# A routed MoE kernel on one core: expert counts packed two to a word, a branch announced earlier, lower halves of rows moved from GpSimd to VectorE

### What does this kernel compute?

```python
def _moe2_ref(x, w_gate, w1, w2, capacity):
    N, D = x.shape
    E = w_gate.shape[1]
    logits = x @ w_gate
    expert_idx = np.argmax(logits, axis=1)
    logits_s = logits - logits.max(-1, keepdims=True)
    probs = np.exp(logits_s)
    probs /= probs.sum(-1, keepdims=True) + 1e-09
    gate_w = probs[np.arange(N), expert_idx]
    ...
    for i in range(N):
        e = expert_idx[i]
        if counts[e] < capacity:
            disp[e, counts[e]] = x[i]
            pos[i] = counts[e]
            counts[e] += 1
            keep[i] = True
    h = np.maximum(np.einsum('ecd,edf->ecf', disp, w1), 0.0)
    y = np.einsum('ecf,efd->ecd', h, w2)
    out = np.zeros((N, D), dtype=np.float32)
    for i in range(N):
        if keep[i]:
            out[i] = gate_w[i] * y[expert_idx[i], pos[i]]
    return out.astype(np.float32)
```

```python
    h = x @ w_in
    g = h * (1.0 / (1.0 + np.exp(-1.702 * h)))
    return (g @ w_out).astype(np.float32)
```

### What does the change do?

Two counts are written to one word, so a sequencer loads four words rather than eight, and takes each count out by a mask or a shift. VectorE makes the words by two operations rather than one. ScalarE and VectorE load all words ahead of the first expert, and none after its first stage. TensorE loads them after pairs 1, 5, 9 and 13 of the sixteen pairs of placing products, and announces expert 0's bodies after the second of the pairs rather than after the last. GpSimd makes the lower half of one row tile rather than of three; VectorE makes the second before it chooses the experts and the last two after at_slot. Each of VectorE's is one operation on 512 columns, no longer two on 256. SyncE loads the second expert's slots ahead of the first expert's token numbers.

```diff
--- before.py
+++ after.py
@@ -73,8 +73,9 @@
     WARM_FIRST, WARM_SECOND = 40, 35
     EARLY_SLOTS_AFTER = 9
     EARLY_SPLITS = STEPS - 3
-    POOL_ROWS = 3
-    COUNTS_AHEAD = 4
+    POOL_ROWS = 1
+    WORDS, PACK = E // 2, 2048
+    assert T < PACK and E % 2 == 0
     HI_STEPS = (1, 2, 4)
     LOW_STEP = 2
     ROW_STEPS = 3
@@ -216,7 +217,8 @@
         logitT = misc("logitT", [2 * E, TB * P])
         slot_idx = misc("slot_idx", [P, NT], I32)
         drop_idx = misc("drop_idx", [P, NT], I32)
-        counts = misc("counts", [P, E], I32)
+        counts = misc("counts", [P, WORDS], I32)
+        odd_counts = misc("odd_counts", [P, WORDS])
         e_gate = misc("e_gate", [P, E, SLT])
         e_token = misc("e_token", [P, E, SLT], I32)
         first_tokens = misc("first_tokens", [P, SLT, 2])
@@ -348,8 +350,9 @@
         split_in_slot = {SPLIT_AFTER + u: u for u in range(EARLY)}
         def row_low(engine, j, done):
             engine.wait_ge(s_rowhi, j + 1)
-            for x0 in range(0, DM, DM // 2):
-                part = slice(x0, x0 + DM // 2)
+            parts = 2 if j < POOL_ROWS else 1
+            for n in range(parts):
+                part = slice(n * DM // parts, (n + 1) * DM // parts)
                 last = engine.tensor_tensor(rows_lo[j][:, part], rows[:, j, part], rows_hi[j][:, part].bitcast(F32),
                                             ALU.subtract)
             last.then_inc(done, 1)
@@ -386,10 +389,11 @@
 
         tiles_of = lambda w: -(-w // P)
 
-        def load_count(engine, e):
-            if e == 0:
+        def load_counts(engine, word):
+            if word == 0:
                 engine.wait_ge(s_counts, 1)
-            return engine.value_load(counts[0:1, e:e + 1], min_val=0, max_val=T)
+            both = engine.value_load(counts[0:1, word:word + 1], min_val=0, max_val=T * (PACK + 1))
+            return [both & (PACK - 1), both >> 11]
 
         block = ctx.enter_context(nc.Block())
 
@@ -424,6 +428,7 @@
                         sp.wait_ge(s_scatter[b], 16 * TB)
                 elif e == 1:
                     sp.wait_ge(s_slots_lo, SLT)
+                    sp.wait_ge(s_scatter[NBLK - 1], 16 * TB)
                 else:
                     sp.wait_ge(s_eT, KT * e)
                     sp.wait_ge(s_etok, e)
@@ -452,7 +457,6 @@
             sp.wait_ge(s_fill, 16 * (SLOTS // P))
 
             def load_first_tokens():
-                sp.wait_ge(s_scatter[NBLK - 1], 16 * TB)
                 for j in range(SLT):
                     sp.dma_start(first_tokens[:, j, :], scratch[j * P:(j + 1) * P, DM:ROW]).then_inc(s_first_tokens, 16)
 
@@ -461,12 +465,12 @@
                 slots_after[U0 + UE * e + UE // 2 - 1] = [e]
             for u in range(unit, UNITS):
                 load_unit(u)
-                if u == U0 + RING - 1:
-                    load_first_tokens()
                 for e in slots_after.get(u, []):
                     load_slots(e)
                     if e == 0:
                         sp.dma_start(numbers[:, :], numbers_in).then_inc(s_numbers, 16)
+                    if e == 1:
+                        load_first_tokens()
 
 
         @block.gpsimd
@@ -746,9 +750,6 @@
 
             def expert(e):
                 by_count(act, f"act{e}", count[e], [PAIRED, CAP], lambda w: relus(e, w))
-                if e == 0:
-                    for n in range(COUNTS_AHEAD, E):
-                        count.append(load_count(act, n))
                 splits = split_in_output(e)
                 for u in splits[:2]:
                     split_hi(act, u)
@@ -765,7 +766,7 @@
                     split_hi(act, u)
                 full_rows(e, 0)
 
-            count = [load_count(act, n) for n in range(COUNTS_AHEAD)]
+            count = [n for word in range(WORDS) for n in load_counts(act, word)]
             for k in range(KT):
                 slots_high(0, k)
             for e in range(E):
@@ -927,12 +928,15 @@
                 link(dve.tensor_tensor(rank_of[:, :], rank_of[:, :], slot_base[:, :], ALU.add))
                 dve.tensor_tensor(slot_idx[:, tiles], rank_of[:, :], dropped[:, :], ALU.add).then_inc(s_slot, 1)
                 if b == NBLK - 1:
-                    dve.tensor_copy(counts[:, :], r_bank[0][:, TB * E:TB * E + E]).then_inc(s_counts, 1)
+                    both = r_bank[0][:, TB * E:TB * E + E].rearrange("p (w a) -> p w a", a=2)
+                    link(dve.tensor_copy(odd_counts[:, :], both[:, :, 1]))
+                    dve.scalar_tensor_tensor(counts[:, :], odd_counts[:, :], float(PACK), both[:, :, 0], ALU.mult, ALU.add)\
+                       .then_inc(s_counts, 1)
                     dve.wait_ge(s_numbers, 16)
                     for j in range(TB):
                         dve.tensor_scalar(at_slot[j][:, :], numbers[:, :], rank_of[:, j:j + 1], None, ALU.is_equal)\
                            .then_inc(s_at_slot, 1)
-                    for j in range(POOL_ROWS, TB):
+                    for j in range(POOL_ROWS + 1, TB):
                         row_low(dve, j, s_rowlo_dve)
                 else:
                     link(dve.tensor_reduce(hot_sum[:, :], onehot[:, :, :].rearrange("p t e -> p e t"), AX.X, ALU.add))
@@ -958,6 +962,7 @@
                         y_low(b, j)
                     for j in range(TB):
                         copy_logitT(b, j)
+                    row_low(dve, POOL_ROWS, s_rowlo_dve)
                 elif b < NBLK - 1 or n < 3:
                     for j in {2: (0, 1), 4: (2, 3)}.get(n, ()):
                         y_low(b, j)
@@ -1093,8 +1098,6 @@
                 splits = splits_of(e)[1 if e else 0:]
                 if e == 0:
                     take_tokens(0)
-                    for n in range(COUNTS_AHEAD, E):
-                        count.append(load_count(dve, n))
                     dve.wait_ge(s_etok, 1)
                 if e + 1 < E:
                     take_tokens(e + 1)
@@ -1109,7 +1112,7 @@
                 for u in splits[2:]:
                     split_lo(dve, u)
 
-            count = [load_count(dve, n) for n in range(COUNTS_AHEAD)]
+            count = [n for word in range(WORDS) for n in load_counts(dve, word)]
             for k in range(KT):
                 slots_low(0, k)
             for e in range(E):
@@ -1506,9 +1509,10 @@
             pairs += [(j, k) for k in range(KT) for j in (TB - 2, TB - 1)]
             for n, (j, k) in enumerate(pairs):
                 late_rows(j, k)
-                if n % 2 and len(count) < E:
-                    count.append(load_count(pe, len(count)))
-            announced = announce(0)
+                if n % 4 == 1:
+                    count += load_counts(pe, n // 4)
+                if n == 1:
+                    announced = announce(0)
             go_on(0, announced, "first", (f"expert0_{WIDTHS[0]}", WIDTHS[0]))
             for e in range(E):
                 for w in WIDTHS:
```

### Where does the old version spend its time?

How to read it: one execution, slowest core, us unless ns; L and a number is a source line. 1 busy time by engine, 2 the same in 40 slices (tenths; PEclk the granted TensorE clock), 3 DMA queues, 4 the chain that set the end, 5 groups by cost and what they waited for, 6 DMA issues and landing times.

```text
span 542.0 us, 8921 instructions
## 1 busy us (share of the span) xinstructions
PE 515.1 (95%) x3366; PEld 431.8 (80%) x3366; DVE 283.3 (52%) x546; ACT 226.7 (42%) x381; POOL 186.9 (34%) x213
## 2 busy tenths in 40 slices
PE   7979999999999999999999999879999999999992
PEld 7768887888888778888878887767998888888881
DVE  5986664545233442224556456634435477757850
ACT  2653555434232222124433435224746266756620
POOL 4864533000000002000000200504667488989941
PEclk9999999999999999999999999889999999999997
DMA  8975342496000002001222632145856387856100
GB/s 283 273 244 178 115 122 93 177 312 211 1 0 2 0 2 78 1 0 43 85 93 92 227 120 97 74 133 182 318 179 226 101 315 276 295 215 215 42 26 31
DMA packets 26411, 74.21 MB, mean 137 GB/s; under 512 B 5487, under 2 KB 5615, under 8 KB 26352
## 3 DMA queue, kind: packets, MB, share of 16 engines
q1 hardware_dynamic: 22080, 66.78, 36.9%
q0 software_dynamic: 3840, 6.32, 3.2%
q10 hardware_dynamic: 432, 0.33, 0.2%
HBM read 60.78 MB, written 18.91 MB: 147 GB/s over the span
## 4 chain that ended last, share of the span: by engine, by line
PE 87%; DVE 7%; issue 4%; ACT 1%; POOL 1%; DVEq 0%; POOLq 0%
PE bank L1172 11%; PE bank L1174 10%; PE bank L1173 10%; PE bank L1218 8%; PE bank L1220 8%; PE bank L1219 8%; PE bank L1185 5%; PE bank L1418 3%; PE bank L1420 3%; PE bank L1419 3%; PE bank L1416 2%; PE bank L1187 2%; PE bank L1384 2%; PE bank L1164 2%; PE bank L1130 1%
## 5 line engine op out<-in xcount | busy, mean ns | idle before, releaser
L343 POOL TENSOR_TENSOR w_lo<-raw,w_hi 128x256 fp32r<-128x256 f32 x100 | 86.1, 896 | 39.7 <-ACT w_hi L327 39.6
L327 ACT ACTIVATE w_hi<-raw 128x1024 fp32r<-128x1024 f32 x80 | 82.8, 1053 | 6.2 <-DMA raw<-dense_units 4.2
L594 ACT ACTIVATE g<-bank 128x512 f32<-128x512 f32 x48 | 28.6, 597 | 133.6 <-PE bank L1174 133.6
L518 POOL DMA_INDIRECT dispatched_rows<-rows,slot_idx x12 | 12.0, 998 | 208.2 <-issue 114.5
L829 DVE SCALAR_TENSOR_TENSOR g<-g,bank 128x512 f32<-128x512 f32 x48 | 32.9, 686 | 96.7 <-ACT g L594 96.7
L1172 PE MATMUL bank<-x_hi,w_hi 128*128 128x512 f32 x192 | 77.7, 405 | 0.2 <-DVE x_lo L822 0.2
L1218 PE MATMUL bank<-w_hi,g_hi 128*128 128x512 f32 x192 | 77.0, 401 | 0.0
L1220 PE MATMUL bank<-w_hi,g_lo 128*128 128x512 f32 x192 | 75.9, 395 | 0.0
L1219 PE MATMUL bank<-w_lo,g_hi 128*128 128x512 f32 x192 | 75.8, 395 | 0.0
L1174 PE MATMUL bank<-x_hi,w_lo 128*128 128x512 f32 x192 | 75.6, 394 | 0.0
L1173 PE MATMUL bank<-x_lo,w_hi 128*128 128x512 f32 x192 | 75.5, 393 | 0.0
(11 more groups left out here) (136 smaller groups left out, 950.5 us busy)
## 6 DMA issues: line engine op xcount, KB each, us to landing
raw<-expert_units SPq DMA_DIRECT2D x64, 512.0 KB, 5.1
raw<-dense_units SPq DMA_DIRECT2D x16, 512.0 KB, 5.4
tile_in<-attention_tiles SPq DMA_DIRECT2D x12, 592.0 KB, 6.9
dispatched_rows<-empty SPq DMA_DIRECT2D x24, 257.0 KB, 12.3
slot_rows<-dispatched_rows SPq DMA_DIRECT2D x24, 257.0 KB, 3.9
tile_in<-attention_tiles SPq DMA_DIRECT2D x12, 384.0 KB, 4.9
out<-rows,e_token POOLq DMA_INDIRECT x24, 4.3
mask<-masks ACTq DMA_DIRECT2D x1, 288.0 KB, 4.8
```

The costliest lines, as they stand in the source:

```text
L327: act.activation(w_hi[u % RING][:, :], raw[u % RING][:, :], ACT.Copy).then_inc(s_whi, 1)
L343: last = engine.tensor_tensor(w_lo[u % RING][:, part], raw[u % RING][:, part], w_hi[u % RING][:, part].bitcast(F32), ALU.subtract)
```

### What were the times without the change?

| what | value |
|---|---|
| median of 3 runs | 544.14 us (543.26 to 544.82) |
| the profiled execution's own time | 543.69 us |
| its span | 542.0 us |
| TensorE busy | 515.1 us (95%) |
| VectorE busy | 283.3 us (52%) |
| ScalarE busy | 226.7 us (42%) |
| GpSimd busy | 186.9 us (34%) |
| share of TensorE in the chain that ended last | 87% |

### What did the forecast say?

TensorE was taken to set the end almost everywhere, but to wait between the dense layer and the experts. Gains of 0.9 + 1.5 - 0.7 + 0.5 + 1.1 = 3.3 us, less a little for reappearing waits, gave 541.2 us (539.6 to 543.0).

### What happened to the run time?

Faster: a run takes 0.79% less time than it did.

The changed kernel takes 539.49 us (median of ten runs, 536.68 to 542.23), beside 543.89 us for the kernel before in ten runs. The ratio is 0.9921, with a 95% interval from 0.9905 to 0.9937: 4.3 us faster by the ratio, 4.4 us by the medians. The direction was right and the size too small.

A forecast was written before the change was run, and what follows sets the result against it.

The forecast's parts named there:

- the 1.5 us that announcing expert 0's branch early was to win ahead of expert 0: Between expert 0's input and its first product: 1.5 us won of at most 1.8 us, since expert 1's targets are still announced.
- The 0.7 us counted as its cost: Among the placing products: load plus announcement take some 2 us, TensorE's queue is about 1.5 us ahead, 0.7 us lost.
- the term for TensorE's four loads fewer: Between the placing products: four of TensorE's eight loads, 0.52 us each, go; only part showed as gaps, 0.5 us won.
- VectorE's chain: Choice of experts to the ranks: GpSimd's subtractions stop earlier, 1.1 us shorter less about 0.2 us for the moved subtraction, 0.9 us won.
- TensorE's wait for expert 1's e_in: TensorE waited 1.13 us for the e_in behind VectorE's count loads; those loads go, 1.1 us won.
- The sum: Over the four places between dense layer and experts: 0.9 + 1.5 - 0.7 + 0.5 + 1.1 = 3.3 us won.
- the 0.4 us taken off for waits that come back: Behind the four places, paced by TensorE: the gain should be kept, less "a little" for waits that reappear.
- less low clock as a possible addition: On TensorE after its idle time: less idle time could spare part of the low clock and add to the gain; no size.

### Why the forecast had the right side and too small a size

**The main cause of the 4.4 us** (543.89 to 539.49 us) is that the counts' loads into registers left the sequencers' way. With the counts packed two to a word, their loads moved and SyncE's loads in the new order, but the row tiles and the announcement as before, the kernel took 540.78 us against 543.57 us: 2.8 us (95% interval 1.3 to 4.1 us). On TensorE eight loads had stood between the sixteen pairs of products that place the rows, the last behind the last product; four were left, behind the second, sixth, tenth and fourteenth pair (counted from one). On VectorE four loads had stood between expert 0 and expert 1. With only those moved ahead in the kernel before, the two groups of transposes that prepare expert 1's input moved from 4.03 to 2.74 us apart, and the kernel took 542.52 us against 544.11 us. In the changed kernel this and 0.28 us behind it are 1.57 us. The rest of the gain came with the row tiles, and the early announcement gave part of it back.

**The step that failed** is the 1.5 us that announcing expert 0's branch early was to win ahead of expert 0. In the changed kernel it wins nothing there: at full clock the way from the last product that places the rows to expert 0's first product was 3.08 us with the announcement early and 2.62 us with it late. The 0.7 us counted as its cost was about right (the placing products took 6.67 us instead of 5.87 us), so that a net gain of 0.8 us became a loss of 1.24 us. The opposite error stands in the term for TensorE's four loads fewer, 0.5 us, which are worth 2.5 us with the announcement late. The forecast also added the two terms as if they didn't touch each other, and the runs show that they do. All kernels of this table have the row tiles as in the changed kernel; "way" is the time from the first placing product to expert 0's first product in one profiled execution.

| counts, announcement | total, us | ratio to before | way, us |
|---|---|---|---|
| eight words, late | 541.09 | 0.994 | 11.20 |
| eight words, early | 539.41 | 0.9928 | 10.31 |
| four words, late | 537.84 and 538.1 | 0.9879 and 0.9892 | 8.49 and 8.63 |
| four words, early | 539.49 and 540.41 | 0.9921 and 0.9929 | 9.56 and 9.75 |

With eight words the early announcement shortened the way by 0.9 us, and with the announcement early the four loads were worth only 0.6 to 0.8 us, and nothing that shows in the total. With four words the early announcement lengthened the way by some 1.1 us. These differences are good to some tenths, for the stretches of lower clock differ between the executions. Why the two parts act on each other isn't shown.

**VectorE's chain: forecast 0.9 us, measured 1.12 us.** The mechanism was right. While GpSimd subtracted, VectorE's three 128x32 operations with two inputs in SBUF took 0.61, 0.44 and 0.65 us, and without it 0.18 to 0.19 us. A reduction with one input took 0.19 us in the midst of it. The Trainium skill's page "SBUF — State Buffer", section "SBUF: two separate sides", says that a VectorE operation with two SBUF inputs and a GpSimd operation that reads SBUF take one shared pair of ports as an exclusive lock, so that the loser waits. The trace agrees: operations with two inputs were slowed, and the one with a single input was not. With this part alone the kernel took 543.15 us against 544.11 us. Beside the moved loads it was worth more: with the announcement late, 540.78 us without it and 537.84 and 538.1 us with it. Why the parts don't add isn't isolated; the mean granted clock was 0.983 without it and 0.987 to 0.989 with it.

**The announcement: forecast 1.5 us won and 0.7 us lost, measured a loss of 1.24 us with four words.** The forecast charged the 1.8 us between expert 0's inputs and its first product almost wholly to the announcement, which stood there, although a count load and the branch stood there too. The changed kernel with the announcement put back behind the placing products took 537.84 and, in a second run, 538.1 us, below the changed kernel's 539.49 and 540.41 us. The intervals of these ratios touch or overlap slightly, so it is the trace that carries the point. There, with the clock full over the whole stretch, the way from the choice of experts to expert 0 took 12.47 us with the early announcement and 11.23 us with the late one. Early, it stalls TensorE for 0.94 us behind the second pair; at the lower clock it was 0.39 us. The idle time before expert 0 stayed: 2.75 us early and 2.28 us late at full clock, of which 1.6 and 1.2 us lay behind the last input's arrival. That the idle time fell from 2.92 us in the kernel before to 1.76 us in the changed one looked like the announcement's gain; with the announcement late and the same stretch of lower clock it was 1.22 us.

**TensorE's loads: forecast 0.5 us, measured 2.5 us in the trace and 3.0 us in the total, with the announcement late.** The two kernels of this comparison differ only in eight words or four and took 541.09 and 538.1 us. The forecast looked at the gaps before single products in the trace before, and took most loads as hidden by the queue. The gaps shown were not the cost. Compared at full clock, the placing products took 7.87 us with eight loads and 5.87 us with four, and the last load, which stood behind the last product, went as well: from the choice of experts to expert 0's first product 13.73 us against 11.23 us. Part of the 3.0 us may be the lower clock, which in the profiled pair fell in expert 0's first stage (up to its first output product) with eight words (9.93 us) and ahead of it with four (7.43 us). The Trainium skill's page "DMA: Bandwidth & Descriptors", section "Latency and other measured facts", gives a floor of about 600 ns for a tensor_load. The trace differs: the loads here took 0.27 to 0.82 us, with medians of 0.27 to 0.54 us by engine and kernel, so the measurement decides.

**TensorE's wait for expert 1's e_in (its input), behind VectorE's late loads: forecast 1.1 us, measured 1.57 us.** The mechanism was right. The forecast took the 1.13 us of the wait, and not the 0.16 us more between the two groups of transposes and the 0.28 us at the start of expert 1.

**The sum.** From the choice of experts to expert 0 the forecast had 1.5 - 0.7 + 0.5 = 1.3 us. At full clock the two parts together give 1.26 us (13.73 to 12.47 us), 2.50 won by the loads and 1.24 lost by the announcement in this order. That the net agrees is partly luck. The profiled pair of before and after showed 1.88 us there (14.16 to 12.28 us), both with a stretch of lower clock; the 0.6 us between the two figures isn't explained. What is left of the shortfall, 2.9 us forecast and 4.3 us in the profiles, is 0.6 us in that stretch, 0.5 us at the wait for e_in and 0.2 us in VectorE's chain, and of the 0.4 us taken off for waits that come back, only 0.26 us came. A net that is nearly right says nothing of its terms: the forecast called the early announcement a gain of 0.8 us, and in the changed kernel it costs 0.9 to 1.2 us in the traces. The forecast also named less low clock as a possible addition and gave it no number: over all runs the mean granted clock was 0.984 to 0.985 before and 0.988 to 0.989 after, though in the two profiled executions it was the same.

### What carries over to other kernels?

Register loads among short products can cost more than the gaps beside them show: here eight rather than four among 32 products made these 2.0 us longer. Count the loads that stand between the value's arrival and the branch, pack small values into one word, and move the loads that an engine needs later to where it waits anyway. Moving control work off the end of a stage to its middle isn't free: it can stall the engine there and gain nothing at the end, so that part is to be timed by itself, and with the other parts in place: it shortened the way to expert 0 with eight loads and lengthened it with four. Before putting an operation on GpSimd in the shadow of VectorE's chain, look whether VectorE's short two-input operations get longer; here each took 0.44 to 0.65 us rather than 0.19 us.

### What did the runs show that had not been expected?

**What the lower clock costs depends on where it falls.** In the profiles of the kernel before and of the changed kernel TensorE's clock fell from 2.4 to 1.2 GHz near 346.4 us and rose near 349.8 us, although the work under it had moved ahead by 1.1 us. One stretch each of the kernel before and of the changed kernel (TensorE busy, granted clock, DMA share, GB/s):

```profile
348.00:349.00 1.00, 1.00 (x4) 0.50 0.00 0
```

```profile
348.00:349.00 1.00, 0.88 (x3) 0.50 0.69 263
```

The changed kernel needed 12.28 us from the choice of experts to expert 0 with that stretch at 1.2 GHz, and 12.47 us in another execution at 2.4 GHz throughout. With the announcement late it was 11.36 us with such a stretch and 11.23 us without: the placing products took 7.07 us rather than 5.87 us, and the way from the last of them to expert 0 took 1.56 us rather than 2.62 us, so that the idle time took up nearly all of it. In a longer stretch this no longer held: with only the loads changed and the clock low for 6.9 us, it was 12.39 us. And in expert 0's first stage, where TensorE is full, nothing takes it up: 7.43 us at full clock and 8.98 us with 3 to 4 us of lower clock.

**Less idle time ahead of the ranks went with a higher mean clock.** TensorE waited 1.38 us for the choice of experts before and 0.27 us after. The mean granted clock of all runs was 0.984 to 0.985 for the kernel before (in three sets of 11 to 29 runs) and 0.983 for each of the two kernels that also leave three row tiles to GpSimd (12 runs each). It was between 0.9865 and 0.989 in each of the seven sets of runs (6 to 12 each) of kernels that leave it one. That 0.004 of 540 us is about 2 us of TensorE's full speed, of which the total shows only a part. That the shorter wait is the reason wasn't isolated.
